# A reordered start, lower halves moved to GpSimd, and gate work woven into the end of attention, in a fused attention, gated-convolution and Fourier-mixing kernel

**Profile.** One profiled execution on the slowest core, in us unless ns is written; L12 is line 12 of the kernel. 1 busy time (PEld: TensorE's weight loads), 2 busy tenths in 40 slices (PEclk: granted clock), 3 DMA queues, 4 the chain that ended last, 5 costly groups with the idle time before them and its releaser, 6 DMA issues.

```text
span 685.2 us, 10351 instructions
## 1 busy us (share of the span) xinstructions
PE 643.5 (94%) x3684; PEld 589.7 (86%) x3684; DVE 392.9 (57%) x642; ACT 308.4 (45%) x611; POOL 225.4 (33%) x238
## 2 busy tenths in 40 slices
PE   3599999999999998989999789999999999999998
PEld 2499988989989988978988779998999999999996
DVE  3378899999999989259955777522222222221112
ACT  2478777777868787344543444331112011201110
POOL 0615364638374534168714347321000000000000
PEclk9999999999999999989999989999999999999999
DMA  6846455555656421111014223000000000000001
GB/s 174 232 104 167 124 147 123 148 128 142 152 139 158 112 71 32 25 30 47 13 26 159 77 109 122 1 1 15 31 0 1 21 25 0 0 29 18 1 1 46
DMA packets 38729, 50.56 MB, mean 74 GB/s; under 512 B 18528, under 2 KB 22880, under 8 KB 38688
## 3 DMA queue, kind: packets, MB, share of 16 engines
q1 hardware_dynamic: 38688, 50.03, 26.8%
HBM read 25.00 MB, written 3.19 MB: 41 GB/s over the span
## 4 chain that ended last, share of the span: by engine, by line
PE 77%; DVE 16%; issue 3%; ACT 3%; DMA 1%; SPq 0%; POOL 0%; DVEq 0%; POOLq 0%
PE psum L1273 58%; PE psum L1360 7%; PE psum L1335 7%; DVE gate L1024 3%; DVE neg_max L973 3%; PE psum L1353 2%; PE psum L1354 2%; DVE x_lo L1030 1%; DVE sums L994 1%; DVE den_floor L1002 1%; DVE den_e L1004 1%; PE psum L1481 1%; DVE g_lo L1060 1%; DVE hash_bits L962 1%; DMA pencol<-in_pen_in 1%
## 5 line engine op out<-in xcount | busy, mean ns | idle before, releaser
L1242 DVE SCALAR_TENSOR_TENSOR h_lo<-psum,h_hi 128x384 fp32r<-128x384 f32 x64 | 35.7, 558 | 171.1 <-ACT h_hi L915 171.1
L915 ACT ACTIVATE h_hi<-psum 128x384 fp32r<-128x384 f32 x64 | 31.5, 492 | 177.2 <-PE psum L1273 177.2
L718 ACT ACTIVATE probs<-psum,neg_max 128x768 f32<-128x768 f32 x96 | 86.9, 905 | 27.3 <-DVE neg_max L973 26.2
L973 DVE TENSOR_REDUCE neg_max<-psum 128x1 f32<-128x770 f32 x96 | 91.0, 948 | 14.1 <-PE psum L1273 11.9
L1273 PE MATMUL psum<-a1k,a1q 128*128 128x384 f32 x192 | 79.4, 414 | 9.8 <-ACT probs L718 7.7
L1273 PE MATMUL psum<-unt_hi,w_hi 128*128 (+1 forms) x256 | 87.0, 340 | 0.0
L1273 PE MATMUL psum<-unt_lo,w_hi 128*128 (+1 forms) x256 | 86.2, 337 | 0.0
L1273 PE MATMUL psum<-unt_hi,w_lo 128*128 (+1 forms) x256 | 85.9, 336 | 0.0
L1273 PE MATMUL psum<-w_lo,h_hi 128*128 128x512 f32 x192 | 75.9, 395 | 0.0
L1273 PE MATMUL psum<-w_hi,h_lo 128*128 128x512 f32 x192 | 75.8, 395 | 0.0
L1273 PE MATMUL psum<-w_hi,h_hi 128*128 128x512 f32 x192 | 74.6, 389 | 0.0
(11 more groups left out here) (154 smaller groups left out, 1411.8 us busy)
## 6 DMA issues: line engine op xcount, KB each, us to landing
w_raw<-in_w SPq DMA_DIRECT2D x8, 1024.0 KB, 7.7
qk_raw<-in_qk SPq DMA_DIRECT2D x16, 384.0 KB, 4.9
a1k<-qk_hi SPq DMA_DIRECT2D x32, 192.0 KB, 3.3
a1q<-qk_hi SPq DMA_DIRECT2D x16, 192.0 KB, 2.8
a2q<-qk_hi SPq DMA_DIRECT2D x16, 192.0 KB, 3.5
a1q<-qk_lo SPq DMA_DIRECT2D x16, 192.0 KB, 3.8
a2k<-qk_lo SPq DMA_DIRECT2D x16, 192.0 KB, 3.8
v<-in_v SPq DMA_DIRECT2D x16, 192.0 KB, 3.1
```

The costliest lines, as they stand in the source:

```text
L718: act.activation(halves(probs[u % PBUF][:, :]), ring("s", u), ACT.Exp, bias=neg_max[:, col:col + 1], accum_out=den[:, col:col + 1]).then_i ...
L915: act.activation(h_hi[:, (j % 2) * HALF:(j % 2 + 1) * HALF], psum[:, j % 2, 0:HALF], ACT.Relu).then_inc(h_hi_ready, 1)
L973: dve.tensor_reduce(neg_max[:, col:col + 1], psum[:, bank:bank + 2, 0:HALF + 1], AX.XY, ALU.max, negate=True).then_inc(max_done, 1)
L1242: dve.scalar_tensor_tensor(h_lo[:, half], psum[:, j % 2, 0:HALF], 0.0, bits(h_hi[:, half]), ALU.max, ALU.subtract).then_inc(h_lo_ready, 1)
```

**Starting point.**

| | before |
|---|---|
| measured time, median of 3 | 686.54 us |
| time of the profiled execution | 687.0 us |
| its span in the profile | 685.2 us |
| TensorE (PE) busy | 643.5 us, 94% |
| VectorE (DVE) busy | 392.9 us, 57% |
| ScalarE (ACT) busy | 308.4 us, 45% |
| GpSimd (POOL) busy | 225.4 us, 33% |

**Computes.**

```python
# 1. attention within hash buckets, 16 heads
q_bucket = sum(((q @ proj) > 0) * 2**arange(6));  k_bucket likewise
s = where(q_bucket == k_bucket, q @ k.T / 8, -1e9);  s -= max(s)
attn = exp(s) / (sum(exp(s)) + 1e-9);  x = heads_to_channels(attn @ v)   # [2, 768, 512]
# 2. gated value
gate = sigmoid(causal_conv(x, conv_w, 5 taps));  x = (gate * (x @ w_val)) @ w_out
# 3. Fourier mixing and a feed-forward block
u = x + real(fft(fft(x, axis=1), axis=2));  un = (u - mean(u)) / sqrt(var(u) + 1e-6)
out = u + relu(un @ w_ch1) @ w_ch2                    # hidden width 2048
```

**Modification.** At the start, the loop begins at `i` = -5. The first pair is hashed outside it, head by head (`hash_first`), each into a score buffer of its own; ScalarE scales and rounds q and k in one pass (no scaling pass of VectorE), VectorE makes the low half from the raw data in one pass, and the sign bits of head 0 go straight into its score operands (`first_bits`, `first_scale_kbits`). The penalty column is loaded first; the low halves of head 0 are stacked by DMAs that ScalarE issues; the loads of heads 2 and 3 are issued before the stacking of head 1, the rounding of heads 2 and 3 moves from steps -4 and -2 to steps -1 and 0, and the hash of pair 1 from step 2 to step 3. At the end, the low halves of x of the first batch (`lo_x`) are made by GpSimd at steps 82, 85, 88 and 91 instead of VectorE at 81, 83, 85 and 87. The sigmoids of the first batch move into the loop, before the last copy of the attention sums, and so does the convolution of slot 6. The first tile of value products is issued before the last weighing but one of the values; the convolution of slot 7 now comes before the low halves of the second batch's x.

```diff
@@ -37,7 +37,8 @@
 S_LEAD, EXP_LEAD = 4, 3
-FIRST = -16
+FIRST = -5
+HASH_1 = 3
 RING = 2
@@ -54,12 +55,14 @@
 def hash_at(i):
-    return i // (2 * T) + 1 if i % (2 * T) == 2 and 0 <= i // (2 * T) + 1 < NPAIR else None
+    if i == HASH_1:
+        return 1
+    return i // (2 * T) + 1 if i % (2 * T) == 2 and 2 <= i // (2 * T) + 1 < NPAIR else None
...
-    uses = []
+    uses = [("first", 0), ("first", 1)]
     for i in range(FIRST, UNITS):
@@ -118,6 +121,7 @@
 X_SLOTS = (80, 82, 84, 86)
+X_LOWS = (82, 85, 88, 91)
@@ -288,7 +292,6 @@
         qk_loaded = [sem(f"qk_loaded{i}") for i in range(RAWS)]
-        first_scaled = sem("first_scaled")
         qk_scaled = sem("qk_scaled")
@@ -298,6 +301,8 @@
         first_kbits = sem("first_kbits")
+        first_hashed = sem("first_hashed")
+        first_ksign = sem("first_ksign")
         set_loaded = [sem(f"set_loaded{i}") for i in range(SETS)]
@@ -430,9 +435,9 @@
-            def stack(n):
...
-                s, hi, lo = n % SETS, bits(qk_hi[n % 2][:, :]), bits(qk_lo[n % RAWS][:, :])
+            def stack_hi(n):
...
+                s, hi = n % SETS, bits(qk_hi[n % 2][:, :])
                 sp.wait_ge(qk_hi_ready, n + 1)
@@ -440,6 +445,11 @@
+            def stack(n):
...
+                s, lo = n % SETS, bits(qk_lo[n % RAWS][:, :])
+                stack_hi(n)
                 low_qk_wait(sp, n)
@@ -467,11 +477,21 @@
+            sp.dma_start(pencol[:, :], pen_in).then_inc(pen_loaded, 16)
             load_qk(0)
...
             load_qk(1)
-            sp.dma_start(pencol[:, :], pen_in).then_inc(pen_loaded, 16)
+            stack_hi(0)
+            load_v(0)
             sp.dma_start(ident[:, :], ident_in).then_inc(ident_loaded, 16)
+            load_qk(2)
+            load_qk(3)
+            stack(1)
+            load_v(1)
+            stack_bits(1)
+            for m in range(2):
+                load_wa(m)
+            sp.dma_start(conv_c[:, :], conv_w).then_inc(conv_loaded, 16)
             for i in range(FIRST, UNITS + 4):
@@ -480,21 +500,14 @@
                     load_v(n + 1)
-                if i % (2 * T) == 11 and 0 <= pair + 2 < NPAIR:
-                    stack(2 * (pair + 2))
+                if i % (2 * T) == 11 and 0 < pair + 2 < NPAIR and i > 0 or i == 1:
+                    stack(2 if i == 1 else 2 * (pair + 2))
                 if i % (2 * T) == 4 and 0 < pair + 1 < NPAIR:
                     stack_bits(2 * (pair + 1))
-                if i % (2 * T) == 5 and 0 < pair + 1 < NPAIR or i == FIRST + 4:
+                if i % (2 * T) == 5 and 1 < pair + 1 < NPAIR or i == 2:
                     stack(2 * (pair + 1) + 1)
-                if i % (2 * T) == 6 and 0 <= pair + 1 < NPAIR:
+                if i % (2 * T) == 6 and 0 < pair + 1 < NPAIR:
                     stack_bits(2 * (pair + 1) + 1)
-                if i == -5:
-                    load_qk(2)
-                    load_qk(3)
-                    for m in range(2):
-                        load_v(m)
-                        load_wa(m)
-                    sp.dma_start(conv_c[:, :], conv_w).then_inc(conv_loaded, 16)
                 if i % (2 * T) == 2 and 2 <= pair + 2 < NPAIR:
@@ -591,6 +604,12 @@
+            def lo_x(c):
...
+                pool.wait_ge(x_hi_ready, c + 1)
+                pool.tensor_tensor(x_lo[:, c * S:(c + 1) * S], xT[:, c * S:(c + 1) * S], bits(x_hi[:, c * S:(c + 1) * S]),
+                                   ALU.subtract).then_inc(x_lo_ready, 1)
@@ -622,14 +641,20 @@
                     pool.wait_ge(x_ready, n)
-                if i % (2 * T) == 6 and 0 < pair + 2 < NPAIR:
+                if i == FIRST:
+                    scale_qk(2)
+                    scale_qk(3)
+                if i % (2 * T) == 6 and 1 < pair + 2 < NPAIR:
                     scale_qk(2 * (pair + 2))
-                if i % (2 * T) == 7 and 0 < pair + 2 < NPAIR:
+                if i % (2 * T) == 7 and 1 < pair + 2 < NPAIR:
                     scale_qk(2 * (pair + 2) + 1)
-                if i % (2 * T) == 9 and 0 < pair + 2 < NPAIR:
-                    lo_qk(2 * (pair + 2))
-                if i % (2 * T) == 11 and 0 < pair + 2 < NPAIR:
-                    lo_qk(2 * (pair + 2) + 1)
+                if i % (2 * T) == 9 and 1 < pair + 2 < NPAIR or i == 0:
+                    lo_qk(2 if i == 0 else 2 * (pair + 2))
+                if i % (2 * T) == 11 and 1 < pair + 2 < NPAIR or i == 1:
+                    lo_qk(3 if i == 1 else 2 * (pair + 2) + 1)
...
+                if i in X_LOWS:
+                    lo_x(X_LOWS.index(i))
@@ -694,18 +719,30 @@
                 if n < 2:
-                    act.wait_ge(first_scaled, n + 1)
-                if n >= 2:
-                    act.wait_ge(qk_scaled, n - 1)
-                    act.wait_ge(hashed, n // 2)
-                    act.wait_ge(set_loaded[(n - 2) % SETS], set_count(n - 2))
+                    act.wait_ge(qk_loaded[n], 16)
+                    act.wait_ge(pen_loaded, 16)
+                    act.activation(qk_hi[n][:, :], qk_raw[n][:, :], ACT.Copy, scale=pencol[:, 1:2]).then_inc(qk_hi_ready, 1)
+                    return
+                act.wait_ge(qk_scaled, n - 1)
+                act.wait_ge(hashed, n // 2)
+                act.wait_ge(set_loaded[(n - 2) % SETS], set_count(n - 2))
                 act.copy(qk_hi[n % 2][:, :], qk_raw[n % RAWS][:, :]).then_inc(qk_hi_ready, 1)
+            def stack_first_lo():
...
+                lo = bits(qk_lo[0][:, :])
+                act.wait_ge(first_lo, 1)
+                act.dma_start(bits(a1q[0][D:P, :]), lo[0:D, :]).then_inc(set_loaded[0], 16)
+                act.dma_start(bits(a2k[0][0:D, :]), lo[D:P, :]).then_inc(set_loaded[0], 16)
...
+            def first_scale_kbits():
...
+                act.wait_ge(first_ksign, 1)
+                act.activation(a2k[0][PEN:MX, :], bits(a2k[0][PEN:MX, :]), ACT.Copy, scale=BIG).then_inc(first_kbits, 1)
...
                 act.wait_ge(bits_ready, pair + 1)
-                if pair == 0:
-                    act.activation(a2k[0][PEN:MX, :], hash_bits[D:D + 32, :], ACT.Copy, scale=BIG).then_inc(first_kbits, 1)
                 rows = slice(D + 32 if pair == 0 else D, P)
@@ -747,8 +784,22 @@
+            hi_qk(0)
+            hi_qk(1)
+            stack_first_lo()
+            first_scale_kbits()
+            scale_kbits(0)
+            def sigmoids(b):
...
+                for c in range(CT):
+                    slot = CT * b + c
+                    act.wait_ge(conv_step, KCONV * (slot + 1))
+                    act.activation(gate[:, slot * S:(slot + 1) * S], gate[:, slot * S:(slot + 1) * S], ACT.Sigmoid).then_inc(gate_ready, 1)
...
                 pair = i // (2 * T)
+                if i == UNITS + 2:
+                    sigmoids(0)
                 if i % 2 == 0 and 0 <= i - 4 < UNITS:
@@ -758,22 +809,14 @@
                     turned_hi(i // 2, 2)
-                if i % (2 * T) == 8 and 0 <= pair + 2 < NPAIR:
-                    hi_qk(2 * (pair + 2))
-                if i % (2 * T) == 10 and 0 <= pair + 2 < NPAIR:
-                    hi_qk(2 * (pair + 2) + 1)
-                if i % (2 * T) == 3 and 0 <= pair + 1 < NPAIR:
+                if i % (2 * T) == 8 and 1 < pair + 2 < NPAIR or i == -1:
+                    hi_qk(2 if i == -1 else 2 * (pair + 2))
+                if i % (2 * T) == 10 and 1 < pair + 2 < NPAIR or i == 0:
+                    hi_qk(3 if i == 0 else 2 * (pair + 2) + 1)
+                if i % (2 * T) == 3 and 1 < pair + 1 < NPAIR or i == HASH_1 + 1:
                     scale_kbits(pair + 1)
...
-            def sigmoids(b):
...
-                for c in range(CT):
-                    slot = CT * b + c
-                    act.wait_ge(conv_step, KCONV * (slot + 1))
-                    act.activation(gate[:, slot * S:(slot + 1) * S], gate[:, slot * S:(slot + 1) * S], ACT.Sigmoid).then_inc(gate_ready, 1)
@@ -852,7 +895,6 @@
-            sigmoids(0)
             for i in range(2 * CT):
@@ -931,39 +973,37 @@
         def _(dve):
-            def scale_qk(n):
...
-                dve.wait_ge(qk_loaded[n], 16)
-                dve.tensor_scalar(qk_raw[n][:, :], qk_raw[n][:, :], pencol[:, 1:2], None, ALU.mult).then_inc(first_scaled, 1)
...
             dve.memset(psum[:, 0:2 * RING, HALF:HALF + 1], CLAMP).then_inc(clamp_ready, 1)
-            dve.wait_ge(pen_loaded, 16)
-            scale_qk(0)
             dve.wait_ge(proj_loaded, 16)
...
-            scale_qk(1)
...
+                dve.wait_ge(pen_loaded, 16)
                 dve.wait_ge(qk_hi_ready, n + 1)
-                dve.tensor_tensor(qk_lo[n][:, :], qk_raw[n][:, :], bits(qk_hi[n][:, :]), ALU.subtract).then_inc(first_lo, 1)
+                dve.scalar_tensor_tensor(qk_lo[n][:, :], qk_raw[n][:, :], pencol[:, 1:2], bits(qk_hi[n][:, :]),
+                                         ALU.mult, ALU.subtract).then_inc(first_lo, 1)
...
+            def first_bits():
...
+                q_rows, k_rows = slice(0, 32), slice(D, D + 32)
```

(78 more changed lines are left out.)

**Estimate beforehand.** The prediction took TensorE to bound the kernel (643.5 of 685.2 us busy), so only its idle time could be won: 8.5 + 1.5 + 1.7 + 1.2 = 12.9 us, giving 673.6 us, range 669 to 679.

**After the run.** Faster: a run takes 1.5% less time than it did.

The changed kernel takes 676.22 us, the median of 4 executions (674.09 to 678.45), against 687.12 us of the kernel before beside it. The ratio is 0.9849 (95% interval 0.9817 to 0.9882), so about 10.4 us are won. The forecast was 673.6 us, between 669 and 679, made of 8.5 us at the start and 4.4 us at the end of attention.

The account below looks back on a forecast made before the run.

Parts of the forecast that it names:

- The first scores 3 us earlier: Start: hashing head 0 alone with one VectorE pass less brings first scores from 16.12 to near 13 us, about 3 us.
- No long stall after them, 5.5 us: Start, after first scores: rounding moved behind the first exponentials leaves no long TensorE stall where 6.19 us stood; 5.5 us.
- The low halves of x on GpSimd, 1.5 us: Last heads of attention, 242 to 268 us: moving low halves of x from VectorE to half-idle GpSimd gives about 1.5 us.
- The wait for the gated value, 1.7 us: Change to value products: early table load and sigmoids cut TensorE's 3.3 us wait to about 1.6 us; 1.7 us.
- The clock after it, 1.2 us: After the gated-value wait: clock at 0.81 for 13 us, worth 2.5 us if it did not fall; half counted, 1.2 us.
- The rival: Pair 1's work fills VectorE, values delayed: all given back plus 1.5 us, 688 us; no own chance (within 0.3% 0.03, slower 0.02).

Follow-up runs that it names:

- the old seam: Changed kernel with sigmoids, last convolution slots and value tiles between attention and value products as before; new start and GpSimd low halves of x stay: 682.44 us, ratio 0.9945.

**Why the prediction was right, and which of its terms were off.**

**The main cause.** The changed kernel takes 10.4 us less because TensorE, which bounds it, stands still for less time in two places, about half in each. With only the start of the change the kernel won 4.7 us (682.03 against 685.72 us), with only its end 5.1 us (681.22 us). TensorE's busy time hardly moved (643.5 and 641.6 us). At the start the first scores come 3.3 us earlier (12.84 us, not 16.12), and the 6.19 us in which TensorE waited for the first exponentials behind the rounding of head 2 are gone, but shorter waits took their place: its waits for exponentials in the first 45 us add up to 7.5 us before, and to 6.4 us in one traced execution of the changed kernel and 3.8 us in another. At the end half of the 3.3 us wait for the first gated value is gone, with the half clock that followed it, and TensorE waits less for VectorE in the last heads.

**The first scores 3 us earlier: right.** 12.84 us in place of 16.12, held by the stacking of head 0, as forecast. The low halves of head 0 are now issued by ScalarE, 3.6 and 3.8 us earlier than before, and took 4.2 and 5.4 us to land where they took 3.7 and 3.8; the transfer that TensorE waited for landed 5.6 us after its issue, where it took 3.5 us. The Trainium skill says so ("DMA: Bandwidth & Descriptors", section "Issuing engines are not separate DMA queues": transfers of all issuing engines run on the same 16 engines and interleave, and a second issuer saves only issue time). The trace agrees: the issue came earlier, and no landing was faster.

**No long stall after them, 5.5 us: the step that failed.** The forecast took the start for 8.5 us in all; alone it measured 4.7 us (2.9 to 6.4 by the interval). The first transposes did come 8.8 us earlier, but by VectorE's second sum of weighed values (the second sums) 1.6 us of that were left in one traced execution and 4.8 us in another. The executions with the start alone show the same two sizes: three lie about 5 us and three about 2 us under the kernel before. The traces show three things that took from the gain.

- *A transfer backlog with a new wait behind it.* The DMA engines are full from 8 to 35 us; they were full from 11 to 32 us before, so what the traces show as changed is the order. The sign bits of head 1 are issued at 17.5 us in both kernels, but the loads of heads 2 and 3 and of the first values, which were issued behind them, are now issued ahead of them. The bits landed 8.4 us after their issue, instead of 3.0. ScalarE's rounding of head 3 reuses the buffer whose transfers those bits are counted with, waits 1.97 us for them, and has the next exponentials behind it; TensorE stood 3.33 us. In another execution the bits took 5.5 us and that wait was 0.26 us. With four loads that are not needed yet (values, two of weights, constants) issued later no execution took more than 676.62 us (nine executions), while four of the nine of the changed kernel took 677.65 us or more. The forecast's remark that the rounding moves behind the first exponentials was true, but it left out that it stays ahead of the next ones.
- *A hash one step later.* The hash of pair 1 and the scores share two PSUM buffers in turn. Put after the scores of unit 7 instead of unit 6, it makes the scores of unit 8 need the exponentials of unit 7, which stand on ScalarE behind the copy of the first weighed values. TensorE waits 1.48 us at that place in every trace with the new start and in none with the old one. No run moved the hash back alone, so the price of 1.48 us is read from the traces only.
- *Half clock behind the long wait.* From the first scores up to the first transposes the matmuls of 384 columns start 0.32 us apart, which is 1.2 GHz; the kernel before runs at that pace there too, so this takes nothing from the gain. But the execution with the 3.33 us wait had score matmuls 0.17 us apart before it and 0.32 us apart behind it, to 33 us. The same work, from those scores to the hash of pair 1, took it 5.3 us, and 3.2 us in the other execution: the wait cost its length and 2.1 us more. Behind the 1.48 us wait the pace stays at 0.17 us.

Of the 3.8 us that the start fell short of the forecast, the later loads gave back 1.4 us at the medians (675.15 against 676.58 us), which the intervals just allow to be noise, and the wait behind the hash accounts for 1.5 us by the traces. The rest is not assigned.

Moving only the rounding of head 3 two steps down took the long wait away and brought nothing (678.13 us): the hash of pair 1 then waited 2.29 us for the low half of head 3. The chain runs through ScalarE, GpSimd, transfers and TensorE, and here one link moved alone shifted the wait.

**The low halves of x on GpSimd, 1.5 us: right in kind, less in size.** From 242 to 268 us, with only the end of the change, TensorE was busy 24.22 us instead of 23.44, so 0.8 us. Over the whole path, the kernel with start and low halves came to the fold (the rounding of the first batch's zero column) at 339.63 us and the kernel with the start alone at 340.62, with second sums 0.16 us apart the other way: 1.2 us. VectorE stays as busy as before, 24.23 and 24.21 of the 26 us: the work of later steps moves up into the time that the low halves leave. TensorE still waits there 1.8 us for VectorE's sums.

**The wait for the gated value, 1.7 us: right.** 3.3 us became 1.8 us, with 1.5 us won. What is left is the last sums and one product, as forecast; the table load (1.28 us) and the sigmoids now run from 280.3 us on, before the last sums.

**The clock after it, 1.2 us: the fall is gone, for 1.1 to 2.3 us.** The forecast counted half of 2.5 us, in doubt whether the clock would still fall. It did not: the granted clock is 1.00 in all six traces with the 1.8 us wait, and 0.86 and 0.80 again between 290 and 300 us when the old seam was put back with its 3.3 us wait. From the first matmul behind the wait to the fold it is 48.34 us in the kernel before, 47.33 us with the seam put back, 47.13 us with the start alone, and 46.07 us in the changed one: 2.3, 1.3 and 1.1 us, so behind the same 3.3 us wait one trace loses about twice what another does. The forecast had halved its 2.5 us out of doubt that the clock would stay up; that 1.2 us meets two of the three traces is luck. The clock gate of the Trainium skill ("TensorE: Matmul & The Clock Gate", section "Part 1: The HAM clock gate") is the mechanism named for this: idle TensorE falls to 1.2 GHz, and work brings 2.4 GHz back. These traces agree: 0.32 us per 384 columns is 1.2 GHz, and 0.17 us is close to the upper level.

**The sum.** Forecast 8.5 + 1.5 + 1.7 + 1.2 = 12.9 us. Measured in parts: 4.7 for the start, and for the end 1.2 us, 1.5 us and 1.1 to 2.3 us by the traces, 3.8 to 5.0 us together, and 5.1 us by the time of the whole kernel. The end came out 0.7 us better, which is within its interval (3.9 to 6.3 us), the start 3.8 us worse, which is not, and the time of 676.22 us lay 2.6 us above the forecast. That it fell between 669 and 679 us is owed in part to the width of that range, which could hold the short start. The rival, that work moved out of the initial stall would fill VectorE and GpSimd so far that all is given back, did not come about: from 45 to 70 us TensorE is busy for all 25.0 us in both kernels, and from 45 to 242 us it waits 4.2 us for VectorE's sums where it waited 5.4.

**What to carry to other kernels.**

A stall at the start can hide transfers: here the kernel before issued its later loads in it, behind the bits that were needed next. Before counting on its whole length, see how full the DMA engines are in it and what is issued ahead of what, and issue first only what the next steps need. When a step moves on one in-order engine, look at what stands behind it there, and at every ring of buffers whose turn changes. A short wait of TensorE can be worth more than its length where the clock falls behind it: here 1.5 us of wait carried 1.1 to 2.3 us of clock.

**What was not expected of the hardware.**

- One program had two kinds of start. In nine executions of the changed kernel the times reach from 674.09 to 679.23 us, and two traces differ by 3.3 us at the second sums, where the same 96 KB transfer landed after 5.5 us in one and 8.4 us in the other, with the DMA engines full in both. Why it differs is open.
- The granted clock in the records and the pace of the matmuls do not always agree at the start. Two traces of the changed kernel give 0.62 and 1.00 from 15 to 35 us, while both contain score matmuls 0.32 us apart; the kernel before has 1.00 there too, with the same pace up to 30 us. There the pace is the better witness.
